# Router logits: the gate as the stationary operand in four column groups, with a second step that adds the four parts

**Trace summary.** The page is one execution under the profiler, slowest core; times in us unless marked ns, Lnnn a source line. Parts: engine busy times, 40 slices in busy tenths (PEclk is TensorE's granted clock), DMA queues, the critical chain, the costliest instruction groups (busy, mean ns, idle before and its releaser), DMA issues. The chain is left out here.

```text
span 1103.9 us, 19585 instructions
## 1 busy us (share of the span) xinstructions
PE 1058.7 (96%) x6802; PEld 837.5 (76%) x6802; DVE 683.1 (62%) x1537; ACT 620.5 (56%) x1306; POOL 91.0 (8%) x134
## 2 busy tenths in 40 slices
PE   5779999999999899999999999999999999999995
PEld 2346666666666699999999999999987888888883
DVE  6977777777778687665756656658753351632320
ACT  4767766676768676665556556556631352622320
POOL 0000000000000000000000100101012331332211
PEclk9999999999999999999999999999998999999997
DMA  6673252352432340000000000101115251531110
GB/s 180 235 250 90 50 173 54 75 152 69 103 98 83 109 161 21 29 29 9 22 30 29 29 1 29 72 7 67 54 39 188 105 211 41 192 111 39 43 38 25
DMA packets 103348, 92.18 MB, mean 84 GB/s; under 512 B 63434, under 2 KB 75082, under 8 KB 103242
## 3 DMA queue, kind: packets, MB, share of 16 engines
q1 hardware_dynamic: 98010, 79.33, 22.9%
q0 software_dynamic: 4192, 11.07, 3.0%
q10 hardware_dynamic: 1056, 0.61, 0.2%
HBM read 66.19 MB, written 25.73 MB: 83 GB/s over the span
## 5 line engine op out<-in xcount | busy, mean ns | idle before, releaser
L1005 PE MATMUL score<-dl_xt,dl_weights 128*128 128x384 f32 x1152 | 220.6, 339 | 0.0
L1005 PEld LDWEIGHTS score<-dl_xt,dl_weights 128*128 128x128 f32 x1152 | 201.8, 188 | 5.0
L586 ACT ACTIVATE at_prob<-at_neg,at_negmax 128x576 f32<-128x576 f32 (+1 forms) x160 | 124.6, 779 | 51.1 <-DVE at_negmax L664 42.0
L1169 ACT ACTIVATE dl_val<-score 128x384 f32<-128x384 f32 x96 | 47.1, 491 | 147.2 <-PE score L1005 146.5
L1259 DVE SCALAR_TENSOR_TENSOR dl_sq<-dl_sq,dl_val 128x384 f32<-128x384 f32 x96 | 53.5, 558 | 113.3 <-ACT dl_sq L1171 113.1
L664 DVE CUSTOM_DVE_ANT_0 at_neg<-score,at_bias 128x576 f32<-128x576 f32 (+1 forms) x160 | 113.9, 748 | 5.0 <-PE score L416 4.5
L1784 PE MATMUL o_acc<-dl_weights,ex_ht_hi 128*128 128x512 f32 (+1 forms) x336 | 109.7, 408 | 2.5 <-issue 2.5
L1753 PE MATMUL score<-dl_weights,ex_xt_hi 128*128 128x512 f32 x336 | 107.3, 401 | 1.4 <-DVE ex_xt_lo L1875 1.4
L431 PE MATMUL o_acc<-at_prob_t,at_v_nat 128*64 128x512 f32 (+1 forms) x320 | 85.7, 616 | 0.6 <-DVE at_o_sb L692 0.6
L1468 POOL DMA_INDIRECT slot_dram<-slot_rows,slot_i x18 | 18.1, 1007 | 772.6 <-DVE slot_i L1340 768.1
L424 PEld LDWEIGHTS pt_b<-id_sb,at_prob 128*128 128x128 f32 (+1 forms) x320 | 32.0, 140 | 62.9 <-issue 48.7
(11 more groups left out here) (217 smaller groups left out, 2164.3 us busy)
## 6 DMA issues: line engine op xcount, KB each, us to landing
dl_raw<-in_moe_w SPq DMA_DIRECT2D x12, 1024.0 KB, 5.7
bias_dram<-at_rows_sb SPq DMA_DIRECT2D x36, 288.0 KB, 2.8
ex_raw_b<-in_moe_w SPq DMA_DIRECT2D x8, 1024.0 KB, 5.9
at_bias<-bias_dram SPq DMA_DIRECT2D x3, 2304.0 KB, 9.3
at_v_nat<-in_v SPq DMA_DIRECT2D x16, 288.0 KB, 3.0
dl_x_nat<-x_dram SPq DMA_DIRECT2D x18, 256.0 KB, 3.0
x_dram<-dl_x_sb SPq DMA_DIRECT2D x6, 768.0 KB, 3.5
at_k_nat<-in_k SPq DMA_DIRECT2D x32, 128.0 KB, 2.8
```

The lines of the kernel that those rows point to most:

```text
L586: nc.scalar.activation(prob[n % 2][0:m, c, :], neg[c][n % 2][0:m, :], ACT.Exp, bias=negmax[c][n % 2][0:m, 0:1], scale=-1.0, accum_out=tota ...
L1005: last = nc.tensor.matmul(h_ps[m % NHB][:, 0:CN], w[f // KT][:, k, fc], x[c % 2][:, k, :], start=k == 0 and n == 0, stop=k == KT - 1 and n ...
L1169: nc.scalar.activation(val[m % 2][:, :], h, ACT.Square).then_inc(act_step, 1)
```

**Timings so far.**

- median of 3 runs: 1106.88 us (1106.65 to 1109.77)
- profiled execution, own time: 1105.64 us
- profiled execution, span: 1103.9 us
- granted TensorE clock, mean: 0.987
- PE busy: 1058.7 us (96%), 6802 matmul records
- PEld busy: 837.5 us (76%)
- DVE busy: 683.1 us (62%)
- ACT busy: 620.5 us (56%)
- POOL busy: 91.0 us (8%)

**Reference program.**

```python
x = _attn_ref(...)                      # 2304 tokens x 512
h = x @ w_in                            # 512 x 2048
x = (h - np.tanh(h)) @ w_out            # 2048 x 512
logits = x @ w_gate                     # 512 x 8
expert_idx = np.argmax(logits, axis=1)
gate_w = softmax(logits)[arange, expert_idx]
for e in range(8):
    xe = x[expert_idx == e]
    out[expert_idx == e] = gate_w * (np.maximum(xe @ w1[e], 0.0) @ w2[e])
```

**Modification.** The operands are swapped. The gate becomes the stationary operand, 128 x 32 wide: eight gate columns, and beside them 24 columns that belong to the next quarters or are zero. The transposed tokens (128 x 128) are the moving operand. The product of quarter k goes to PSUM partitions 32k to 32k + 31, so four matmuls leave four parts, unadded and with the tokens along the free axis. ScalarE copies the parts of all three tiles (128 x 384) to SBUF, over `x2_t[0]`. Then `sum_logits` runs three matmuls per chunk, with 128 tokens' parts as the stationary operand and a 128 x 8 matrix `pick` of zeros and ones as the moving one; their result lies as the logits did before. For the last chunk, `turn_hidden` now stands between `logits` and `sum_logits`. In the next to last chunk's slots, `choose` and `ranks` come one slot later. Some small buffers move to free columns of another.

```diff
-        gate_sb = buf("gate_sb", [P, KT, NE])
+        gate_sb = buf("gate_sb", [P, KT + GROUP // NE - 1, NE])
         ids_sb = buf("ids_sb", [P, NTT], I32)
         down_sb = buf("down_sb", [P, NE])
+        pick = buf("pick", [P, NE])
+        parts_sb = x2_t[0][:, :, :].rearrange("p k t -> p (k t)")[:, 0:CN]
...
+        PARTS_READ = [FT - 1] * (CHUNKS - 2) + [11]
+        SUM = [FT] * (CHUNKS - 2) + [12]
+        CHOOSE = [FT + 1] * (CHUNKS - 2) + [13]
+        RANK = [FT + 3] * (CHUNKS - 2) + [14]
...
+        PARTS = P
...
             def logits(c, j):
+                pe.wait_ge(pick_set, 2)
                 for k in range(KT):
-                    last = nc.tensor.matmul(route[:, j * NE:(j + 1) * NE], x2_t[j][:, k, :], gate_sb[:, k, :],
-                                            start=k == 0, stop=k == KT - 1)
+                    gate = gate_sb[:, k:k + GROUP // NE, :].rearrange("p k e -> p (k e)")
+                    last = nc.tensor.matmul(route[k * GROUP:(k + 1) * GROUP, PARTS + j * P:PARTS + (j + 1) * P], gate,
+                                            x2_t[j][:, k, :], start=True, stop=True)
                 if j == CH - 1:
-                    last.then_inc(logits_done, 1)
+                    last.then_inc(parts_done, 1)
+            def sum_logits(c):
+                pe.wait_ge(parts_read, c + 1)
+                pe.wait_ge(pick_set, 2)
+                for j in range(CH):
+                    last = nc.tensor.matmul(route[:, j * NE:(j + 1) * NE], parts_sb[:, j * P:(j + 1) * P], pick[:, :],
+                                            start=True, stop=True)
+                last.then_inc(logits_done, 1)
...
-                    if c == LATE - 1 and j == CH - 1:
+                    logits(c, j)
+                c = side(SUM, m)
+                if c is not None:
+                    if c == LATE - 1:
                         pe.wait_ge(seen_set, FULL_CHUNKS + 1)
                         nc.tensor.matmul(route[:, SUMS], ones[:, :], seen[:, :], start=True, stop=True)
-                    logits(c, j)
+                    sum_logits(c)
...
             experts.turn_hidden(pe, 1)
+            sum_logits(LATE)
             ranks(LATE)
...
+            def read_parts(c):
+                act.wait_ge(parts_done, c + 1)
+                nc.scalar.activation(parts_sb, route[:, PARTS:PARTS + CN], ACT.Copy).then_inc(parts_read, 1)
...
+                c = side(PARTS_READ, m)
+                if c is not None:
+                    read_parts(c)
...
+            read_parts(LATE)
...
+                    nc.vector.memset(gate_sb[:, KT:KT + GROUP // NE - 1, :], 0.0).then_inc(pick_set, 1)
+                    dve.wait_ge(id_in, 16)
+                    ident = id_sb[:, :]
+                    same = bass.AP(ident.tensor, ident.offset, [ident.ap[0], [1, NE], [GROUP, KT]])
+                    nc.vector.tensor_reduce(out=pick[:, :], in_=same, op=ALU.add, axis=AX.X).then_inc(pick_set, 1)
```

More of the change, by code:

```diff
@@ L789 @@
 SCRATCH_AT = EARLY_AT + 2 * SLOT_COLS - DM
-assert (FULL_CHUNKS - 1) * CN // NE >= P and SCRATCH_AT + 13 * NE <= DM
+assert (FULL_CHUNKS - 1) * CN // NE >= P and SCRATCH_AT + 16 * NE <= DM
 def dense_and_routing(nc, stay, mem, attention, ctl, first_ctl, slot_i, rows_sb, w_in, w_out, w_gate, before, token_ids, down_order, upto,
@@ L803, in sem @@
             return stay.enter_context(nc.semaphore("dl_" + name))
-        WQ = FF // DM
+        WQ, GROUP = FF // DM, P // KT
         def keep(name, shape, dt=F32):
@@ L831, in dense_and_routing @@
         tile_ids_sb = buf("tile_ids_sb", [1, TILES + 2])
-        top, first, total, guarded, e_cols, at = (buf(n, [P, CH]) for n in ("top", "first", "total", "guarded", "e_cols", "at"))
+        top, first, total, e_cols, at = (buf(n, [P, CH]) for n in ("top", "first", "total", "e_cols", "at"))
         rank_i, block_i = buf("rank_i", [P, CH], I32), buf("block_i", [P, CH], I32)
@@ L835, in dense_and_routing @@
         seen_new = buf("seen_new", [P, NE])
-        padded, tiles_i = buf("padded", [1, NE], I32), buf("tiles_i", [1, NE], I32)
-        most_i = buf("most_i", [1, 1], I32)
-        most = x_nat[0:1, 1, SCRATCH_AT + 12 * NE:SCRATCH_AT + 12 * NE + 1]
+        padded, tiles_i, most_i = (x_nat[0:1, 1, SCRATCH_AT + n * NE:SCRATCH_AT + (n + 1) * NE].bitcast(I32) for n in (13, 14, 15))
+        most, most_i = x_nat[0:1, 1, SCRATCH_AT + 12 * NE:SCRATCH_AT + 12 * NE + 1], most_i[:, 0:1]
         starts, offsets, used_ids, is_most, others, first_place, is_first, first_of = (
@@ L869, in dense_and_routing @@
         route_read = sem("route_read")
+        parts_done, parts_read, pick_set = sem("parts_done"), sem("parts_read"), sem("pick_set")
         step = sem("step")
@@ L880, in dense_and_routing @@
         X2_TURN = [{8: 0, 10: 1, 12: 2} if c < CHUNKS - 1 else {4: 0, 6: 1, 8: 2} for c in range(CHUNKS)]
-        CHOOSE = [FT + 1] * (CHUNKS - 2) + [12]
-        RANK = [FT + 3] * (CHUNKS - 2) + [13]
+        PARTS_READ = [FT - 1] * (CHUNKS - 2) + [11]
+        SUM = [FT] * (CHUNKS - 2) + [12]
+        CHOOSE = [FT + 1] * (CHUNKS - 2) + [13]
+        RANK = [FT + 3] * (CHUNKS - 2) + [14]
         PLACE = [FT + 5] * (CHUNKS - 2) + [15]
@@ L1014, in sync @@
             x2_tiles = x2_dram[0:TOK, :].rearrange("(c t p) n -> c p t n", p=P, t=CH)
-            for dst, src in ((gate_sb[:, :, :], w_gate.rearrange("(k p) e -> p k e", p=P)), (before_sb[:, :], before),
+            for dst, src in ((gate_sb[:, 0:KT, :], w_gate.rearrange("(k p) e -> p k e", p=P)), (before_sb[:, :], before),
                              (ids_sb[:, :], token_ids), (down_sb[:, :], down_order.to_broadcast([P, NE])),
@@ L1324, in weigh @@
                 then(nc.vector.tensor_reduce(out=total[:, :], in_=expd[:, :, :], op=ALU.add, axis=AX.X))
-                then(nc.vector.tensor_scalar_add(guarded[:, :], total[:, :], 1e-9))
-                then(nc.vector.reciprocal(rows_sb[:, tiles, 1].bitcast(F32), guarded[:, :]))
+                then(nc.vector.tensor_scalar_add(total[:, :], total[:, :], 1e-9))
+                then(nc.vector.reciprocal(rows_sb[:, tiles, 1].bitcast(F32), total[:, :]))
             def put(c):
```

**Forecast.** TensorE's own order was taken to bound the kernel where the change acts. Terms of -0.5 (slots), +0.3 (later choice) and +0.4 us summed to +0.2, giving 1107.1 us, no change, range 1103.8 to 1110.8.

**Effect.** Faster: a run takes 0.5% less time than it did.

The changed kernel takes 1101.14 us (median; 1098.93 to 1103.20) against 1106.84 us before in the same comparison: ratio 0.995, 95% interval 0.9932 to 0.9967, faster by 3.7 to 7.5 us. The forecast was 1107.1 us and no change, with a range that began at 1103.8.

The account below looks back on a forecast made before the run.

Parts of the forecast that it names:

- a tile's logits: Dense slots: 8 records at about 0.045 us plus 0.2 us of edges, 0.56 us per tile, against 0.81 before.
- the adding: Slots: adding matmuls load 128 columns, 6 records of 0.101 us, about 0.65 us per chunk with edges, 3.3 us for five.
- five chunks gain 0.5 us: Dense slots: fifteen tiles save 3.8 us, five chunks' adding costs 3.3 us, so the slots gain 0.5 us.
- The old 0.81 us: Slots before: one tile's logits take 0.81 us for 8 records, 0.101 us each, paced by the 128-column weight load.
- The 0.20 us for entering and leaving the groups: Dense slots: 0.2 us per tile for entering and leaving the column groups, within the 0.56 us.
- the record in four groups: New logits: a record with 32 stationary and 128 moving columns takes about 0.045 us.
- 1102 us: Faster case: records of 0.03 us and no edges for the groups would give a kernel time of 1102 us.
- The forecast's way to a slower kernel: Slots: groups don't overlap or shape switches drain; 0.1 us records, 0.3 us edges lose 7.8 us, giving 1115 us.
- a choice 0.3 us later: Last chunk: logits 1.3 us, transposes 1.0, adding 0.65 put VectorE's start near 823.7 us, 0.3 us later.
- a wait for it 1 us longer: Last chunk: TensorE's wait for the choice, 0.54 us before, grows about 1 us as transposes no longer fill it.
- a clock that might fall earlier: Last chunk: should the clock fall earlier for the longer wait, up to 1 us more.

Follow-up runs that it names:

- Each half of the change alone: Two runs against the kernel before: new logits in the dense slots only, 1101.75 us (0.9953); new logits in the last chunk only, 1103.79 us (0.9974).

**Why the forecast of no change was wrong.**

**What made the kernel faster.** By the traces 4.9 us, in three parts: 2.6 us in the last expert tile, where a stall for instructions went away because the added code moved the rest of TensorE's program; 1.7 us in the dense slots, where the router's matmuls became cheaper; 0.5 us in the stretch with the last chunk's routing, where the clock stood at its lower level for a shorter time. The largest part has nothing to do with the router.

**The term that was missing: where the code lies.** The forecast added up work and waits at the change and took the rest of the kernel as fixed. That is the step that failed: the rest gave 2.6 us. In the kernel before, the last tile's down projection took 1.99 us from its first row in the timeline to the next, 1.27 us of it idle; the same step took 0.84 us in the changed kernel and 0.57 us in a run at full speed. The clock stayed at its lower level for 6.8 us around it, after the change for 3.4 us; from that tile's transposes to the last matmul it took 18.9 and 19.4 us in two traces, after the change 16.5 and 16.6. Each half of the change alone gave 16.6 as well. That it is the code's place was shown without touching the work: with 16 idle waits at the head of TensorE's program before the change the stall moved ahead of the first matmul (19.9 us), with 32 it was gone (15.0), with 512 it was back in its old place (19.3), and 324 in the changed kernel brought it back one record further on (18.7). In the five traces with the stall the last tile took 18.7 to 19.9 us, in the nine without it 15.0 to 16.7. Each time the stall was there, TensorE's queue fetched three 16 KiB blocks of code around that point, and two each time it was not. The Trainium skill ("Runtime: NRT & Kernel Launch", "Instruction fetch mechanics") says that code comes in blocks of 16 KiB, 256 instructions, ahead of use as long as it runs on in order, and that a jump outside the window costs a stall; the fetches of 16384 bytes agree, and so does their distance in the slots, about 128 matmul records with a weight load each. The runs add that an edge just behind the target of the jump costs a second one.

**What such a stall is worth in the total is less sure.** With 32 waits the last tile was 4 us shorter, but the routing of the last chunk and the tiles behind it were 2.5 us longer in the same trace (27.1 against 25.4 to 26.1 us, and 236.3 against 235.0 to 235.2), and the measured ratio was 0.9988 (0.9972 to 1.0003). In the first of these the clock stood at its lower level for 13.7 us in place of 10.2, in the second lies a wait of 0.77 us for gathered rows that the two traces of before do not have. And of the 4 us, 1.6 are no stall: other runs without it took 16.6 us with the clock at its lower level for 3.4 us, and here it never fell.

**The slots: right mechanism, size off.** The forecast was that a tile's logits fall from 0.81 to 0.56 us, the adding costs 0.65 us per chunk, and five chunks gain 0.5 us. The old 0.81 us and the adding were about right (0.68 us for the adding behind transposes: 0.59 from its start to the next matmul of the slot, 0.09 ahead of it). The new logits were not: they hold the queue for 0.44 us per tile, where the forecast had 0.56. The 0.20 us for entering and leaving the groups was right in this place (0.22). The term that was mis-sized is the record in four groups: the forecast put it at 0.045 us, near attention's averages of 0.07 us (four groups, 288 columns) and 0.049 us (two groups, 64 columns), and it measured 0.027. Four records start within 0.02 us and the next four 0.11 us behind them. Attention's single records showed this already: four of 288 columns within 0.02 us, the next four 0.24 us behind, and an estimate in proportion to the columns gives 0.027 us for 128. So each of the first four chunks gained 0.41 us in place of 0.10, the fifth 0.1 us, which was not traced, and all slots 1.7 us in place of 0.5. The error is small beside the terms, but the result was their difference. The forecast also named 1102 us, for records of 0.03 us and no edges. That the time came out near it is chance: in that case the slots would have gained 5 us, and they gained 1.7.

**The groups do overlap, and the edges are real.** The forecast's way to a slower kernel, groups that do not run beside each other, was tested by putting all four quarters in one group: 8 records then took 0.99 us in place of 0.35, the slots 9.0 us more than before, where the forecast had named 7.8 for this case, and the kernel 1114.49 us, 8.5 us above before. The edges are half of what a tile costs or more: with the three tiles of a chunk in one go, the kernel took 1096.42 us, 0.9919 of before, and a chunk 0.67 us less than in the changed kernel, 0.33 us for each visit to the groups that went away. The Trainium skill ("TensorEngine Tiling (Array Packing)", "Key Properties") says that a change of the tiling mode drains TensorE, while tiles of one mode work in parallel; the trace agrees with both, by the gap of about 0.2 us ahead of the next full-width load and the four records that start within 0.02 us.

**The last chunk.** The forecast was a choice 0.3 us later, a wait for it 1 us longer and a clock that might fall earlier, 0.7 us more in all; the stretch came out 0.5 us shorter. Measured from the experts' first matmul, the first matmul behind the choice came 0.2 us sooner (10.55 against 10.74 us), since the 24 records took 0.80 us and not 1.3. The wait of the weight load there did grow, from 0.54 to 1.32 us. The clock fell later, not earlier: in two traces each, 11.4 and 11.9 us behind the experts' first matmul before, 13.5 and 14.0 us after. So the tail of the routing ran at 2.4 GHz that had run at 1.2 (the granted clock from 826 to 832 us was 0.50 before and 0.69 after). From that matmul to the second tile's first it took 4.9 us in place of 6.2 and 6.7; of these 1.2 to 1.7 us, 1.1 to 1.2 were given back in the second tile, most of it when TensorE came to wait 1.03 and 1.26 us for the gathered rows, where it had waited not at all and 0.51 us before. So the longer wait for the choice, the heart of this part of the forecast, was not a cost: what stood behind it came earlier all the same. Moving the adding ahead of the hidden transposes, on top of the three tiles in one go, cut that wait to 0.30 us and changed nothing in the total (1096.77 against 1096.42 us); but 0.61 us of it came back as a wait for ScalarE's copy of the parts, so that run is no test of a much earlier choice.

**The stretch of the last chunk goes by the clock.** From the experts' first matmul to their first down projection it took 24.9 to 25.2 us in the five traces in which the clock stood at its lower level for 6.8 us of it, 25.4 to 26.1 us where that was 10.2 us, and 26.4 to 27.1 us where it was 13.7 us. With the changed last chunk it was 6.8 us in all these five traces, and in a sixth of 25.8 us with the new logits in the last chunk alone; with the old one it was 10.2 or 13.7 in seven. In the run with one column group, whose logits are longer, the stretch took 28.0 us with 10.2 us at the lower level. In the one run that tells the two apart the place of the code did not set this stretch: with 324 waits, the changed kernel's blocks of code were fetched where those of the kernel before are (1.0 us ahead of the experts' first matmul and 28.8 us behind it, against 1.0 and 29.0), and the stretch stayed at 25.1 us.

**Left open.** Why the clock falls 9 to 10 us behind the experts' first matmul in some traces of the old last chunk and 11 to 12 us behind it in others, and why it did not fall at all in the last tile of two runs, is not shown.

**What to carry to other kernels.**

A small stationary operand in four column groups pays only for many records in one go: entering and leaving cost as much as eight to twelve records (0.22 to 0.33 us against 0.027 us each), so collect them first (here the ratio fell from 0.995 to 0.992), and check that the groups and not the swap are what is paid for. When a change of instructions moves the time by a few microseconds, cut the trace into stretches and look at those it cannot reach; if they moved, add idle instructions ahead of unchanged code and see whether the gain comes and goes with its place. A wait that grows need not cost anything: compare when the work behind it starts, and look for the next wait, which may take up the gain. And where matmuls run in groups, read single records and not the average of a merged row.

**What the runs showed of the hardware that was not expected.**

- Records of 128 float32 columns in four groups of 32 columns start in fours: four within 0.02 us, the next four 0.11 us later, 0.027 us each. In one group the same ones start 0.109 us apart. Four groups did four times the work in the same time, but for the edges of 0.22 to 0.33 us.
- At the jump to the last tile's down projection TensorE was idle for 2.4 to 2.7 us in all traces but one; 1.4 to 1.6 us of that lie behind the moment at which the operand was ready. A block edge shortly behind the jump's target cost another 0.7 to 2.5 us (idle at "issue" of 1.27 us with the edge behind two records, 4.94 us in all with the edge ahead of them).
- Waits in a row on a semaphore that is already up take up half as much of a code block as as many matmuls and weight loads: with 256 of them the fetches of 16384 bytes in the slots came 65 matmul records earlier on average, where one block holds about 128 of them and as many loads, and with 512 the fetches and the stall were back in their old places.
- With the stall the clock is lower for longer: the last tile took 15.0 us with no half-speed stretch in it, 16.6 us with one of 3.4 us, and 18.7 to 19.9 us with the stall and one of 6.8 us.
